# Experts: rows for the final sum by a load of their own, the gate's sum from the exponential, the token copied by GpSimd

### Which function is being tuned?

```python
out = x.copy()
do_compute = (x @ w_skip) > 0
xc = x[do_compute]
logits = xc @ w_gate
e_idx = np.argmax(logits, axis=1)
probs = np.exp(logits - logits.max(-1, keepdims=True))
probs /= probs.sum(-1, keepdims=True) + 1e-09
gate_w = probs[np.arange(len(xc)), e_idx]
for e in range(8):                      # w1: 512 x 1024, w2: 1024 x 512
    h = np.maximum(xc[e_idx == e] @ w1[e], 0.0)
    y[e_idx == e] = gate_w[e_idx == e, None] * (h @ w2[e])
out[do_compute] = xc + y                # N = 4608 tokens, 512 columns
```

### Which lines change?

A tile's rows are loaded twice: into e_rows as before, and by a second DMA straight into e_kept, issued by SyncE in the loop pass of the tile before, after that tile's exponential, token copy and the result of the tile before it. ScalarE's copy from e_rows to e_kept is gone, and load_tile no longer waits for it. The exponential writes its row sum to e_sum by accum_out, so VectorE's reduce_sum is gone, and e8's sum is read from e_sum. The copy of the token number into token_i moves from VectorE to GpSimd, which does it before it waits for the result.

```diff
+                def load_kept(i):
+                    row = row_of(i)
+                    token_ready.wait(sp, i)
+                    e_done.wait(sp, i)
+                    result_ready.wait(sp, i)
+                    sp.sem_inc(kept_turns, 1)
+                    sp.dma_start(e_kept[:, bass.ds(i % 2, 1), :]..., lists[bass.ds(row, P), :]).then_inc(kept_in, 16)
+
+                sp.dma_start(e_kept[:, 0, :], lists[0:P, :]).then_inc(kept_in, 16)
...
+                def load_next(i):
+                    load_tile(i + 2)
+                    load_kept(i + 1)
...
-                    tiles(sp, e, lambda i: load_tile(i + 2))
+                    tiles(sp, e, load_next)
...
-                def take_rows(i):
-                    act.wait_ge(e_rows_in, 16 * i + 16)
-                    result_ready.wait(act, i)
-                    nc.scalar.activation(e_kept[...], e_rows[:], ACT.Copy).then_inc(kept.sem, 1)
...
-                    result_ready.wait(act, i + 1)
+                    act.wait_ge(kept_in, 16 * i + 16)
+                    gate_taken.wait(act, i)
                     nc.scalar.activation(e8[:], e_kept[..., C_LOGIT:C_LOGIT + NE]...,
-                                         ACT.Exp).then_inc(e_done.sem, 1)
-                    take_rows(i + 1)
+                                         ACT.Exp, accum_out=e_sum[:]).then_inc(e_done.sem, 1)
...
                     sent.wait(dve, i)
-                    nc.vector.tensor_copy(token_i[:], e_kept[..., C_TOKEN:C_TOKEN + 1]...)
                     y_ready.wait(dve, i + 1)
...
                     e_done.wait(dve, i + 1)
-                    nc.vector.reduce_sum(gate[:], e8[:], AX.X).then_inc(g_chain, 1)
-                    dve.wait_ge(g_chain, 3 * i + 1)
-                    nc.vector.tensor_scalar(gate[:], gate[:], 1e-9, None, ALU.add).then_inc(g_chain, 1)
-                    dve.wait_ge(g_chain, 3 * i + 2)
+                    nc.vector.tensor_scalar(gate[:], e_sum[:], 1e-9, None, ALU.add).then_inc(gate_taken.sem, 1)
+                    gate_taken.wait(dve, i + 1)
                     nc.vector.reciprocal(gate[:], gate[:]).then_inc(g_chain, 1)
...
                 def tile(i):
+                    pool.wait_ge(kept_in, 16 * i + 16)
+                    nc.gpsimd.tensor_copy(token_i[:], e_kept[..., C_TOKEN:C_TOKEN + 1]...).then_inc(token_ready.sem, 1)
+                    token_ready.wait(pool, i + 1)
                     result_ready.wait(pool, i + 2)
```

More of the change, by code:

```diff
@@ L260, in network @@
     e8 = exp_mem.put("e8", [P, NE])
+    e_sum = exp_mem.put("e_sum", [P, 1])
     gate = exp_mem.put("gate", [P, 1])
@@ L1635, in network @@
             p_y = ps("pe_y", [P, DM])
-            xT_ready, kept = Count(sem("xT_ready"), 1), Count(sem("kept"), 1)
+            xT_ready, kept_in, token_ready = Count(sem("xT_ready"), 1), sem("kept_in"), Count(sem("token_ready"), 1)
             xT_hi_done, xT_lo_done = Count(sem("xT_hi_done")), Count(sem("xT_lo_done"))
@@ L1640, in network @@
             hT_ready, hT_hi_done, hT_lo_done = Count(sem("hT_ready"), 2), Count(sem("hT_hi_done")), Count(sem("hT_lo_done"), 2)
-            y_ready, e_done, result_ready = Count(sem("ey_ready"), 1), Count(sem("e_done")), Count(sem("result_ready"))
+            y_ready, e_done, result_ready = Count(sem("ey_ready"), 1), Count(sem("e_done"), 1), Count(sem("result_ready"), 1)
             stored, sent = sem("e_stored"), Count(sem("e_sent"), 2)
-            g_chain, store_turns, loads_over, cleared = sem("g_chain"), sem("store_turns"), sem("loads_over"), sem("cleared")
+            gate_taken, g_chain, kept_turns, store_turns, loads_over, cleared = Count(sem("gate_taken"), 1), sem("g_chain"), sem("kept_turns"), sem("store_turns"), sem("loads_over"), sem("cleared")
             def w1_p(e, part, ch, half):
@@ L1668, in load_weights, with row_of @@
                         load_piece(sp, e, i)
+                def row_of(i):
+                    return sp.value_load(list_rows[0:1, i:i + 1] if isinstance(i, int) else list_rows[0:1, bass.ds(i, 1)],
+                                         min_val=0, max_val=(NE - 1) * REGION + TOKENS)
                 def load_tile(i):
-                    row = sp.value_load(list_rows[0:1, i:i + 1] if isinstance(i, int) else list_rows[0:1, bass.ds(i, 1)],
-                                        min_val=0, max_val=(NE - 1) * REGION + TOKENS)
-                    kept.wait(sp, i)
+                    row = row_of(i)
                     xT_ready.wait(sp, i)
                     sp.dma_start(e_rows[:], lists[bass.ds(row, P), :]).then_inc(e_rows_in, 16)
+                def load_kept(i):
+                    row = row_of(i)
+                    token_ready.wait(sp, i)
+                    e_done.wait(sp, i)
+                    result_ready.wait(sp, i)
+                    sp.sem_inc(kept_turns, 1)
+                    sp.dma_start(e_kept[:, bass.ds(i % 2, 1), :].rearrange("p a n -> p (a n)"), lists[bass.ds(row, P), :]
+                                 ).then_inc(kept_in, 16)
+                sp.dma_start(e_kept[:, 0, :], lists[0:P, :]).then_inc(kept_in, 16)
                 sp.wait_ge(lo_done, NR)
@@ L1689, in _ @@
                 sp.wait_ge(e_rows_in, 16 * last + 32)
+                sp.sem_inc(loads_over, 1)
+                sp.wait_ge(kept_in, 16 * last + 16)
                 sp.sem_inc(loads_over, 1)
@@ L1743, in _ @@
                 h_done.grant(act)
+                e_done.grant(act)
                 def high_xT(i):
@@ L1747, in high_xT @@
                     nc.scalar.activation(exT[0][:], p_xT[:], ACT.Copy).then_inc(xT_hi_done.sem, 1)
-                def take_rows(i):
-                    act.wait_ge(e_rows_in, 16 * i + 16)
-                    result_ready.wait(act, i)
-                    nc.scalar.activation(e_kept[:, bass.ds(i % 2, 1), :].rearrange("p a n -> p (a n)"), e_rows[:], ACT.Copy
-                                         ).then_inc(kept.sem, 1)
                 def tile(i):
@@ L1766, in tile @@
                                              ).then_inc(hT_hi_done.sem, 1)
-                    result_ready.wait(act, i + 1)
+                    act.wait_ge(kept_in, 16 * i + 16)
+                    gate_taken.wait(act, i)
                     nc.scalar.activation(e8[:], e_kept[:, bass.ds(i % 2, 1), C_LOGIT:C_LOGIT + NE].rearrange("p a n -> p (a n)"),
-                                         ACT.Exp).then_inc(e_done.sem, 1)
-                    take_rows(i + 1)
+                                         ACT.Exp, accum_out=e_sum[:]).then_inc(e_done.sem, 1)
                 high_xT(0)
-                act.wait_ge(e_rows_in, 16)
-                act.wait_ge(cleared, 3)
-                nc.scalar.activation(e_kept[:, 0, :], e_rows[:], ACT.Copy).then_inc(kept.sem, 1)
                 for e in range(NE):
@@ L1787, in _ @@
             def _(dve):
-                for s in (kept, hT_lo_done):
-                    s.grant(dve)
+                hT_lo_done.grant(dve)
+                gate_taken.grant(dve)
+                result_ready.grant(dve)
                 def take_lows(e, pieces):
@@ L1802, in take_result @@
                     sent.wait(dve, i)
-                    nc.vector.tensor_copy(token_i[:], e_kept[:, bass.ds((i + 2) % 2, 1), C_TOKEN:C_TOKEN + 1].rearrange("p a n -> p (a n)"))
                     y_ready.wait(dve, i + 1)
@@ L1819, in tile @@
                     e_done.wait(dve, i + 1)
-                    nc.vector.reduce_sum(gate[:], e8[:], AX.X).then_inc(g_chain, 1)
-                    dve.wait_ge(g_chain, 3 * i + 1)
-                    nc.vector.tensor_scalar(gate[:], gate[:], 1e-9, None, ALU.add).then_inc(g_chain, 1)
-                    dve.wait_ge(g_chain, 3 * i + 2)
+                    nc.vector.tensor_scalar(gate[:], e_sum[:], 1e-9, None, ALU.add).then_inc(gate_taken.sem, 1)
+                    gate_taken.wait(dve, i + 1)
                     nc.vector.reciprocal(gate[:], gate[:]).then_inc(g_chain, 1)
-                    dve.wait_ge(g_chain, 3 * i + 3)
+                    dve.wait_ge(g_chain, i + 1)
                 nc.vector.memset(p_y[:], 0.0).then_inc(cleared, 1)
@@ L1841, in _ @@
             def _(pool):
-                nc.gpsimd.memset(e_kept[:], 0.0).then_inc(cleared, 1)
+                nc.gpsimd.memset(e_kept[:, 1, :], 0.0).then_inc(cleared, 1)
                 sent.grant(pool)
+                token_ready.grant(pool)
                 past = pool.to_reg(TOKENS - 1)
                 def tile(i):
+                    pool.wait_ge(kept_in, 16 * i + 16)
+                    nc.gpsimd.tensor_copy(token_i[:], e_kept[:, bass.ds(i % 2, 1), C_TOKEN:C_TOKEN + 1].rearrange("p a n -> p (a n)")
+                                          ).then_inc(token_ready.sem, 1)
+                    token_ready.wait(pool, i + 1)
                     result_ready.wait(pool, i + 2)
```

### Where does the old version spend its time?

How to read it: one execution, slowest core, us unless ns; L and a number is a source line. 1 busy time by engine, 2 the same in 40 slices (tenths; PEclk the granted TensorE clock), 3 DMA queues, 4 the chain that set the end, 5 groups by cost and what they waited for, 6 DMA issues and landing times.

```text
span 1378.4 us, 20173 instructions
## 1 busy us (share of the span) xinstructions
PE 1313.6 (95%) x6984; PEld 1132.5 (82%) x6984; DVE 717.5 (52%) x1748; ACT 499.3 (36%) x952; POOL 234.1 (17%) x214
## 2 busy tenths in 40 slices
PE   5897999999999999999999999999779999999997
PEld 4676888888888999999999999999657888888776
DVE  6844456355441227655676555775867222222843
ACT  4644455455443422222222222222456332223733
POOL 4834253232310200000000000000200000000000
PEclk9999999999999999999999999999889999999999
DMA  8726655444312581322013332121577111111821
GB/s 219 205 73 177 175 148 145 129 138 130 107 69 92 144 300 45 116 104 92 20 73 103 115 116 66 42 93 70 199 261 275 46 39 46 39 46 39 296 71 41
DMA packets 136033, 162.22 MB, mean 118 GB/s; under 512 B 45042, under 2 KB 90098, under 8 KB 135952
## 3 DMA queue, kind: packets, MB, share of 16 engines
q1 hardware_dynamic: 130112, 147.63, 34.4%
q0 software_dynamic: 5120, 12.19, 2.3%
q10 hardware_dynamic: 720, 1.35, 0.3%
HBM read 109.05 MB, written 56.98 MB: 120 GB/s over the span
## 4 chain that ended last, share of the span: by engine, by line
PE 85%; DVE 6%; DMA 2%; ACT 2%; issue 2%; POOL 1%; SPq 0%; DVEq 0%; ACTq 0%; POOLq 0%
PE p_h L767 28%; PE p_y L797 27%; PE pe_y L1732 9%; PE pe_h L1721 9%; DVE e L294 3%; PE p_x L635 2%; PE p_s L606 2%; PE p_t L619 2%; PE pe_hT L1713 2%; PE p_x L590 1%; PE pe_xT L1702 1%; DMA raw_first<-in_k 1%; DMA w_raw<-in_moe_w_out 0%; DVE total L1213 0%; ACT e L291 0%
## 5 line engine op out<-in xcount | busy, mean ns | idle before, releaser
L1229 DVE TENSOR_TENSOR g_lo<-g_full,g_hi 128x384 fp32r<-128x384 f32 x192 | 121.3, 632 | 285.3 <-ACT g_hi L1064 285.3
L767 PE MATMUL p_h<-x_hi,win_hi 128*128 128x384 f32 x768 | 264.9, 345 | 0.5 <-DVE x_lo L1224 0.5
L767 PE MATMUL p_h<-x_hi,win_lo 128*128 128x384 f32 x768 | 259.4, 338 | 0.0
L767 PE MATMUL p_h<-x_lo,win_hi 128*128 128x384 f32 x768 | 258.3, 336 | 0.0
L1062 ACT ACTIVATE g_full<-p_h 128x384 f32<-128x384 f32 x192 | 94.1, 490 | 416.7 <-PE p_h L767 416.5
L797 PE MATMUL p_y<-wout_hi,g_hi 128*128 128x512 f32 x576 | 230.9, 401 | 0.0
L797 PE MATMUL p_y<-wout_hi,g_lo 128*128 128x512 f32 x576 | 227.3, 395 | 0.0
L797 PE MATMUL p_y<-wout_lo,g_hi 128*128 128x512 f32 x576 | 226.7, 394 | 0.0
L1329 DVE CUSTOM_DVE_ANT_0 product<-rows,w_score 128x512 f32<-128x512 f32 x297 | 186.6, 685 | 0.0
L1732 PE MATMUL pe_y<-e,hT 128*128 128x512 f32 x672 | 170.1, 402 | 4.7 <-DVE hT L1813 4.7
L1721 PE MATMUL pe_h<-e,exT 128*128 128x512 f32 x672 | 169.7, 402 | 1.5 <-DVE exT L1798 1.5
(11 more groups left out here) (170 smaller groups left out, 1376.8 us busy)
## 6 DMA issues: line engine op xcount, KB each, us to landing
e_raw<-in_moe_w SPq DMA_DIRECT2D x64, 512.0 KB, 5.3
xT_hi<-x_hi SPq DMA_DIRECT2D x24, 384.0 KB, 3.6
xT_lo<-x_lo SPq DMA_DIRECT2D x24, 384.0 KB, 4.3
y_half<-y_sb SPq DMA_DIRECT2D x12, 768.0 KB, 4.8
x_hi<-xT_hi SPq DMA_DIRECT2D x12, 768.0 KB, 6.0
x_lo<-xT_lo SPq DMA_DIRECT2D x12, 768.0 KB, 7.6
rows<-y_half SPq DMA_DIRECT2D x12, 768.0 KB, 4.6
out<-rows SPq DMA_DIRECT2D x12, 768.0 KB, 3.6
```

Of the source, the lines that this page charges most:

```text
L767: last = nc.tensor.matmul(p_h[s % 2][:, 0:BT], win[pw][:, slot, ch * P:(ch + 1) * P], x[px][:, ch, cols], start=ch == 0 and i == 0, stop=c ...
L1229: nc.vector.tensor_tensor(g[s % G_RING][1][:], g_full[s % 2][:], g[s % G_RING][0][:].bitcast(F32), ALU.subtract).then_inc(g_lo_done, 1)
```

### How long did it take before?

| | us |
|---|---|
| median of 3 runs | 1382.18 (1378.44 to 1383.04) |
| profiled execution, its own time | 1380.18 |
| span of the profiled execution | 1378.4 |
| TensorE (PE) matmuls busy | 1313.6 (95%) |
| VectorE (DVE) busy | 717.5 (52%) |
| ScalarE (ACT) busy | 499.3 (36%) |
| GpSimd (POOL) busy | 234.1 (17%) |

### What did the forecast say?

TensorE was taken to bound the experts' stage. Per change of expert 0.53 + 0.15 - 0.1 = 0.58 us, six times 3.5 us, off 1382.18 us gave 1379 us, range 1375.5 to 1382.5 us.

### Faster or slower?

The kernel needs nearly the same time, 0.25% less.

The changed kernel takes 1378.31 us (median, 1376.05 to 1380.05) against 1381.74 us before, measured again beside it: the ratio is 0.9975, with a 95% interval of 0.9968 to 0.9982. The forecast was 1379 us, within 0.3%.

The account below looks back on a forecast made before the run.

Parts of the forecast that it names:

- The place of the gain: Experts' stage: time can come back only in TensorE's twelve waits at expert changes, 4.6 us for h_act and 4.7 for hT.
- ScalarE's copy from e_rows to e_kept holds the conversions up by 0.53 us: ScalarE at each change of expert: removing the copy ahead of eight weight conversions starts them 0.53 us earlier.
- The sum in the exponential costs about 0.1 us: ScalarE's exponential: its added row sum costs an estimated 0.1 us per change of expert; no profile row showed the price.
- The step that failed: VectorE at each change of expert: it converts the pieces after ScalarE, so it also starts 0.53 us earlier.
- The token copy on VectorE, 0.15 us: VectorE between its conversions and hT: losing the 152 ns token copy gives 0.15 us per change of expert.
- The sum per change of expert: Each of six expert changes: 0.53 + 0.15 - 0.1 = 0.58 us gained, 3.5 us in all, at most 9.3.
- The second load and GpSimd's token copy do not show: Per tile: the 264 KB load is issued about 12.5 us before need, the token copy precedes the result; neither costs time.
- The slower side: New load queues behind weight pieces, delaying a short expert's last exponential; conversions over 1 us late six times: 1389 us; slower 0.07.

### Why was the prediction right?

The main cause: at each of the six changes of expert VectorE starts the low parts of eight weight pieces when two things are done, ScalarE's first high piece and VectorE's own gate operations, and VectorE's end decides when TensorE goes on. The change moves both forward: the load in place of ScalarE's copy lets ScalarE start 0.44 us sooner behind its exponential, and the sum taken off VectorE lets VectorE follow by 0.43 us. In the changed kernel the two are ready almost together: ScalarE's first piece ends near 1274.11 us and releases VectorE at 1274.16 us, and the reciprocal ended 0.21 us of idle time before that, which is as close as it came in the runs in which the reciprocal itself released the conversions. One expert with one tile took 14.49 us and takes 14.02 us. With the second load alone it took 14.26 us, with all but the second load 14.52 us.

- **The place of the gain.** The prediction put it into TensorE's twelve short waits at the six changes of expert, 9.3 us in all. They fell to 6.5 us, and the stage of the experts shrank by 2.81 us, which is 6 x 0.47 us. Right.

- **ScalarE's copy from e_rows to e_kept holds the conversions up by 0.53 us.** Right. Two such copies put ahead of the conversions again made an expert change 1.03 us longer and the kernel 1384.5 us; the same two copies in ScalarE's gaps left it at 14.01 us and the kernel at 1377.6 us. What counts is where the copy stands, not that ScalarE has it to do.

- **The sum in the exponential costs about 0.1 us.** It does: the read of the accumulator is an instruction of its own, 192 ns long, and takes 0.09 us of ScalarE's pace (1272.97 to 1273.06). The step that failed is another: the prediction let VectorE start its conversions earlier by the same amount as ScalarE, as a consequence of the missing copy alone, and booked the sum as a cost only. VectorE's conversions could not have followed, since its three gate operations would then have been the last to end. With the copy gone and nothing else done, VectorE's conversions started 0.21 us behind the end of its own reciprocal, and 0.23 of the 0.53 us arrived. Taking one of the three operations away shortens that chain by 0.18 us or so: with the sum put back on VectorE in the changed kernel, an expert took 14.21 us instead of 14.02 us. So the exponential's sum saves 0.19 us per change of expert, but only together with the load. Alone, with the token copy moved too, it left the time where it was: 1381.0 us, ratio 1.0004 (0.9995 to 1.0013). That the forecast gain on VectorE came out (0.53 - 0.1 = 0.43 us, as measured) is therefore luck: the reason given for it holds for ScalarE only.

- **The limit could be read before.** In the kernel before, the reciprocal ended at 1275.03 us and the conversions started at 1275.47 us, 0.44 us later. In the two runs in which the reciprocal released them, the handover took 0.21 us. So VectorE had 0.23 us of slack to give, and not 0.53 us; this is what the load alone brought.

- **The token copy on VectorE, 0.15 us.** Mis-sized: its duration is 152 ns, but the operation behind it started 0.07 us after it, so that is what its removal gives there, about half of what the prediction took off for it. The sum per change of expert was put at 0.58 us and is 0.43 + 0.07 = 0.50 us on VectorE's timeline; 0.47 us reach the stage. Two kernels that differ only in the place of the token copy have distances of 14.26 and 14.21 us, so its price there is about 0.05 us. The load with the sum, and the token copy left on VectorE, was not run.

- **The second load and GpSimd's token copy do not show.** Right for the time. The load lands 2.7 us after its issue (median). At the change of expert near 1287 us it is issued late, at 1292.05 us, and the exponential that reads it starts at 1300.89 us. The last store is issued 1.57 us after the start of the last result, where it was 1.60 us. The prediction did not mention one effect: SyncE waits for GpSimd's token copy before it issues the second load, and the loads of the weight pieces come behind it on SyncE. At a one-tile expert the first of them is issued 6.67 us after the start of ScalarE's conversions (1039.59 and 1032.92 us), where it was 2.34 us in the kernel before (1035.57 and 1033.23) and is 2.63 us with the second load alone, where SyncE does not wait for GpSimd. No time is lost by it here, but the reserve is small: with the two extra copies in ScalarE's gaps ScalarE once waited 0.16 us for a weight piece (at 1055.12 us).

- **The slower side** was a new load that lands late and holds up the exponential. It did not happen: ScalarE shows no wait for this load. A near relative of it can be made: when the second load was left out and ScalarE's copy was made to wait for GpSimd's token copy of the tile just finished, ScalarE stood still for 4.04 us at such a change of expert and the kernel took 1400.0 us.

The sum forecast 3.5 us less (1382.18 to about 1379 us); measured are 1381.74 - 1378.31 = 3.4 us. The trace accounts for 2.81 us of them. The other 0.6 us lie within the uncertainty (the interval of the ratio spans 2.5 to 4.4 us) and have no cause that was shown. The agreement to 0.1 us is therefore partly luck: with 0.07 us for the token copy the sum would have given 3.0 us.

On the chain of gate operations, the Trainium skill ("VectorE: DVE Perf Modes", section "The DRAIN you can't avoid") says that a VectorE operation that takes a per-partition value written by the operation right before it as its scalar operand reads it stale when nothing stands between them, and that a semaphore or one other VectorE operation between them removes this. No run here left the semaphores out. What the trace shows is the pace of such a chain with them, 0.18 to 0.19 us from one to the next.

### What carries over to other kernels?

When an instruction is taken away ahead of a block that two engines work through one behind the other, ask for both engines what releases the block, and how much earlier the second-last releaser is than the last: only that difference is gained until it moves too. The idle time in front of the block shows it, less the handover. A busy engine's instruction costs only where something waits behind it; the same copy was worth half a microsecond ahead of the conversions and nothing in a gap of the same loop.

### What did the runs show of the hardware that was not expected?

- **An exponential with a sum is two instructions on ScalarE.** The second is 192 ns long, as long as the exponential itself (200 ns), but both overlap with what follows: start to start they take 0.10 and 0.09 us. The copy of 128x528 is 635 ns long and takes 0.53 us of pace. The Trainium skill ("VectorE: DVE Perf Modes", section "Two Vector instructions with no wait between them") tells of the same split for VectorE's accumulator output. These traces show it on ScalarE.

- **GpSimd is late at a change of expert.** Its token copy follows the store by 1291.12 - 1284.82 = 6.3 us there, and the trace names no releaser for most of it. GpSimd's timeline of the changed kernel, an ordinary tile and then a change of expert:

```profile
1269.68 0.18 POOL L1860 CAST token_i<-e_kept 128x1 uint32 x1 [2.34 <-DMA out<-result,token_i]
1284.82 0.98 POOL L1865 DMA_INDIRECT out<-result,token_i  x1 [14.96 <-DVE result L1818]
1291.12 0.60 POOL L1860 CAST token_i<-e_kept 128x1 uint32 x1 [5.32 <-issue]
```

  Since the second load waits for this copy, it is issued at 1292.05 us there, 5.2 us after the exponential at 1286.88 us; in the tile before it was 0.6 us (1273.46 and 1272.87). It costs nothing here, because the rows are first read at 1300.89 us. What GpSimd does in those 5 us stays open. Where SyncE does not wait for GpSimd, with the second load alone, the load and the weight pieces behind it are not late.

- **The first matmuls of the stage do not run equally fast in kernels that differ by little.** TensorE enters the stage after a wait of 13.5 us for the first rows (13.4 us with the sum put back). The granted clock from 1008 to 1012 us and from 1012 to 1016 us (start:end, length, busy time of TensorE, its weight loads, VectorE, ScalarE and GpSimd with counts, clock, DMA share, GB/s), before:

```profile
1008.00:1012.00 4.00, 4.00 (x11) 3.12 (x11) 2.39 (x4) 0.73 (x1) 0.00 (x0) 0.52 0.83 215
1012.00:1016.00 4.00, 4.00 (x24) 3.29 (x22) 0.69 (x1) 1.38 (x3) 0.00 (x0) 1.00 0.91 370
```

  and with the sum put back on VectorE:

```profile
1008.00:1012.00 4.00, 2.50 (x8) 1.82 (x9) 2.77 (x5) 1.88 (x2) 1.25 (x2) 0.50 0.80 285
1012.00:1016.00 4.00, 4.00 (x11) 3.12 (x10) 1.33 (x2) 0.00 (x0) 0.00 (x0) 0.50 1.00 398
```

  The clock is at 0.50 (1.2 GHz) after the wait and goes to 1.00 (2.4 GHz) at a time that is not tied to the first matmul: in the kernel before it had begun to rise by 1012 us, 4.5 us after the first pe_h (1007.54 us); with the sum put back it was still at 0.50 up to 1016 us, 5.5 us after the first pe_h (1010.54 us). The first 17 matmuls of the stage took 6.17 us in the one and 6.76 us in the other, a difference of 0.59 us, where the sum on VectorE costs 0.19 us at one change of expert. In the changed kernel they took 6.17 us, as before. That is why the distance between two blocks of conversions, and not the stage as a whole, was used to tell the theories apart.
